# Moving the square of a spline activation from ScalarE to VectorE

**Profile.** The page is one execution under the profiler, slowest core; times in us unless marked ns, Lnnn a source line. Parts: engine busy times, 40 slices in busy tenths (PEclk is TensorE's granted clock), DMA queues, the critical chain, the costliest instruction groups (busy, mean ns, idle before and its releaser), DMA issues.

```text
span 950.0 us, 12944 instructions
## 1 busy us (share of the span) xinstructions
PE 912.9 (96%) x4626; PEld 742.8 (78%) x4626; DVE 660.2 (69%) x813; ACT 633.2 (67%) x821; POOL 268.2 (28%) x202
## 2 busy tenths in 40 slices
PE   4789999999999999999999979999999999999996
PEld 3678788888888888888888767888888888888884
DVE  7866656555655556555333499988988888898883
ACT  5566664556455554654566688888788787887872
POOL 3454500000010000000054545344334244353223
PEclk9899999999999999999999999999999999999999
DMA  6434313112111211120133220020010010100001
GB/s 188 114 108 119 98 40 106 39 34 63 55 35 34 84 39 56 60 73 1 34 100 92 75 67 1 1 67 0 0 66 0 11 55 0 35 32 0 33 1 37
DMA packets 27511, 48.68 MB, mean 51 GB/s; under 512 B 5312, under 2 KB 8384, under 8 KB 27456
## 3 DMA queue, kind: packets, MB, share of 16 engines
q1 hardware_dynamic: 27456, 48.00, 17.0%
HBM read 36.18 MB, written 9.44 MB: 48 GB/s over the span
## 4 chain that ended last, share of the span: by engine, by line
PE 81%; DVE 10%; issue 4%; ACT 3%; POOL 1%; POOLq 0%; DMA 0%; DVEq 0%; SPq 0%; ACTq 0%
PE acc L1073 19%; PE h_pair L1057 18%; PE acc L1117 18%; PE at_pair L1095 9%; PE h_pair L1095 9%; PE at_pair L999 2%; DVE growth L793 2%; PE at_pair L1018 2%; PE at_pair L1013 2%; PE at_bank L1027 1%; DVE s L884 1%; DVE t L893 1%; DVE s L889 1%; POOL g_lo L513 1%; DVE g L864 1%
## 5 line engine op out<-in xcount | busy, mean ns | idle before, releaser
L513 POOL TENSOR_TENSOR g_lo<-g,g_hi 128x1024 fp32r<-128x1024 f32 x48 | 116.9, 2434 | 231.8 <-DVE t L893 227.3
L864 DVE SCALAR_TENSOR_TENSOR g<-h_pair,t 128x512 f32<-128x512 f32 x96 | 66.4, 692 | 161.4 <-ACT t L618 161.3
L615 ACT ACTIVATE t<-h_pair,half 128x512 f32<-128x512 f32 x96 | 66.0, 688 | 116.2 <-PE h_pair L1057 114.6
L1073 PE MATMUL acc<-g_hi,w_hi 128*128 128x512 f32 x288 | 117.4, 408 | 0.0
L1057 PE MATMUL h_pair<-x_hi,w_hi 128*128 128x512 f32 x288 | 113.3, 393 | 3.2 <-DVE x_lo L857 3.2
L1117 PE MATMUL acc<-g_hi,w_hi 128*128 128x512 f32 x288 | 113.9, 395 | 1.5 <-POOL g_lo L513 1.4
L624 ACT CAST g_hi<-g 128x512 fp32r<-128x512 f32 x96 | 59.6, 621 | 83.2 <-DVE g L864 83.2
L1073 PE MATMUL acc<-g_hi,w_lo 128*128 128x512 f32 x288 | 113.7, 395 | 0.0
L1073 PE MATMUL acc<-g_lo,w_hi 128*128 128x512 f32 x288 | 113.6, 395 | 0.0
L1117 PE MATMUL acc<-g_lo,w_hi 128*128 128x512 f32 x288 | 113.6, 394 | 0.0
L1117 PE MATMUL acc<-g_hi,w_lo 128*128 128x512 f32 x288 | 113.6, 394 | 0.0
(11 more groups left out here) (136 smaller groups left out, 2017.4 us busy)
## 6 DMA issues: line engine op xcount, KB each, us to landing
w_raw<-w SPq DMA_DIRECT2D x32, 384.0 KB, 3.3
f_in<-fC SPq DMA_DIRECT2D x48, 96.0 KB, 2.8
k_in<-kC SPq DMA_DIRECT2D x48, 96.0 KB, 2.5
q_in<-qC SPq DMA_DIRECT2D x48, 96.0 KB, 2.3
mlp_out<-o_sb SPq DMA_DIRECT2D x18, 256.0 KB, 3.1
x_raw<-mlp_out SPq DMA_DIRECT2D x6, 768.0 KB, 4.4
outT<-o_sb SPq DMA_DIRECT2D x18, 256.0 KB, 2.0
v_in<-vC SPq DMA_DIRECT2D x22, 192.0 KB, 2.5
```

Of the source, the lines that this page charges most:

```text
L513: nc.gpsimd.tensor_tensor(g2_lo[r][:, :, :], g2[r][:, :, :], g2_hi[r][:, :, :].bitcast(F32), ALU.subtract).then_inc(lo2_ready, 1)
L615: nc.scalar.activation(t1[n % 2][:, :], h1[n % 2], ACT.Relu, scale=0.5, bias=half[:, :]).then_inc(relu1_ready, 1)
L864: nc.vector.scalar_tensor_tensor(out=g1[n % 2][:, :], in0=h1[n % 2], scalar=1.0, in1=t1[n % 2][:, :], op0=ALU.max, op1=ALU.min).then_inc(g ...
L1073: mm = nc.tensor.matmul(acc[o][:, :], w[:, at:at + P], g[n % R1][:, :], start=(t == 0 and j == 0), stop=(t == TILES - 1 and j == 2))
```

**Starting point.**

| what | value |
|---|---|
| time, median of 3 runs | 951.74 us (950.18 to 952.66) |
| profiled execution: its own time | 951.74 us |
| profiled execution: span of the trace | 950.0 us |
| TensorE (PE) busy in the whole span | 912.9 us (96%) |
| VectorE (DVE) busy | 660.2 us (69%) |
| ScalarE (ACT) busy | 633.2 us (67%) |
| GpSimd (POOL) busy | 268.2 us (28%) |
| busy from 200 to 300 us: PE, DVE, ACT, POOL | 100.00, 55.90, 56.71, 5.15 us |
| busy from 60 to 100 us: PE, DVE, ACT, POOL | 37.46, 25.55, 25.56, 19.18 us |
| busy from 700 to 800 us (layer 2): PE, DVE | 100.00, 87.46 us |

**Task.**

```python
def _moe_ref(x, w_in, w_out):
    h = x @ w_in                       # (3072, 384) @ (384, 2048)
    beta = 1.0
    neg = h <= -beta
    pos = h >= beta
    g = np.where(pos, h, np.where(neg, 0.0, (h + beta) ** 2 / (4.0 * beta)))
    return (g @ w_out).astype(np.float32)   # (3072, 2048) @ (2048, 384)

# x = attention output; x = _moe_ref(x); result = _moe2_ref(x)
# _moe2_ref: the same two products, with a rational function between them
```

**Modification.** ScalarE keeps the relu and drops the square. VectorE makes the square, written as min(t, 1) times t, and joins the pieces by a maximum with h instead of by max(h, 1) and a minimum. For h at or above 1 the first operation yields t, which is no larger than h. The buffers and the semaphores between the operations stay: `s1_ready` is now raised and awaited by VectorE itself.

```diff
             def spline_in(n):
...
                 nc.scalar.activation(t1[n % 2][:, :], h1[n % 2], ACT.Relu, scale=0.5,
                                      bias=half[:, :]).then_inc(relu1_ready, 1)
-                act.wait_ge(relu1_ready, n + 1)
-                nc.scalar.activation(t1[n % 2][:, :], t1[n % 2][:, :], ACT.Square).then_inc(s1_ready, 1)
...
-            def spline_join(n):
+            def spline_square(n):
+                dve.wait_ge(relu1_ready, n + 1)
+                nc.vector.scalar_tensor_tensor(out=t1[n % 2][:, :], in0=t1[n % 2][:, :], scalar=1.0,
+                                               in1=t1[n % 2][:, :], op0=ALU.min, op1=ALU.mult).then_inc(s1_ready, 1)
+
+            def spline_max(n):
                 dve.wait_ge(s1_ready, n + 1)
                 if n >= 2:
                     dve.wait_ge(lo1_ready, n - 1)
-                nc.vector.scalar_tensor_tensor(out=g1[n % 2][:, :], in0=h1[n % 2], scalar=1.0, in1=t1[n % 2][:, :],
-                                               op0=ALU.max, op1=ALU.min).then_inc(g1_ready, 1)
+                nc.vector.tensor_tensor(g1[n % 2][:, :], h1[n % 2], t1[n % 2][:, :], ALU.max).then_inc(g1_ready, 1)
...
-                spline_join(n)
+                spline_square(n)
+                spline_max(n)
```

**Forecast.** The prediction took TensorE to bound the kernel where the change acts. It summed 951.7 + 0 + 0.1 to 0.8 to about 952.1 us, with a range of 950.5 to 954.2 us.

**Effect.** New time over old: 1.0078, so slower.

The changed kernel takes 958.53 us (median of 5 runs, 958.5 to 961.23), the kernel before 952.47 us beside it (5 runs). The ratio is 1.0078, with a 95% interval of 1.0065 to 1.0090. The medians are 6.1 us apart; the ratio, taken over all runs, stands for 7.4 us (6.2 to 8.6).

What follows compares the result with a forecast made beforehand.

Steps and rivals of the forecast that it cites:

- idle time was taken for room: Layer 1, 100 to 500 us: VectorE idles 1.7 us ahead of each of 78 joins, more than the 0.69 us coming in.
- 0.1 to 0.8 us at the one wait ahead of it: Start of layer 1: TensorE's 2.5 us wait for the state addition, behind the query rescaling, was to add 0.1 to 0.8 us.
- the 0: From 100 us on: nothing was to reach TensorE, so this term added 0 us.
- a step of 0.06 us: Chain relu, square, join, cast, remainder: same number of steps and engine crossings, only the middle one grows by about 0.06 us.
- The way to the slow side: Before 100 us: VectorE's backlog beside GpSimd's splitting makes four groups wait 0.7 to 1.2 us more, about 955.5 us; slower: 0.12.

**Why the prediction was wrong.**

**The main cause.** In the first 16 of 96 steps of layer 1 the loop of VectorE and ScalarE had no room left against TensorE, which already waited 2.5 and 0.4 us for VectorE in the kernel before, and the square was put into VectorE's queue just there. In the changed kernel these waits are 3.6 us, near 60 us, and 2.1 us, near 110 us, and a third of 1.4 us stands ahead of step 16; the trace loses 4.05, 1.6 and 1.6 us at them, the first in part by a lower clock of TensorE. With only the 80 squares behind step 15 moved, the time stayed (952.58 us against 951.96, ratio 1.0003). With only those of steps 0 to 3 moved it rose by 3.1 us, with only those of steps 4 to 15 by 4.8 us. What made that stretch tight is GpSimd, which computes the low parts of the weights there and slows VectorE (a scan of four pieces took 2.96 us beside it and 1.60 us without these subtractions): with all squares on VectorE and these subtractions replaced by fills, the kernel took 946.43 us and TensorE waited for VectorE nowhere in the 96 steps once they had begun.

**The step that failed: idle time was taken for room.** The forecast was that 1.7 us of idle ahead of each join, more than the square's 0.69 us, would take the square up, so that nothing would be lost behind 100 us, and 0.1 to 0.8 us at the one wait ahead of it. Measured in the traces were 3.2 us in place of the 0, by the waits near 110 us and ahead of step 16, and 4.05 us in place of the 0.1 to 0.8. Two things are wrong with the step. The figure was a mean from 100 to 500 us, which is taken over 78 joins, and the tight steps are the first 16, which end at 125.5 us. And there the idle ahead of the join, which the profile puts down to ScalarE's t, is VectorE's own delay come back: ScalarE rounds g of one step, then makes the relu of the next, then VectorE joins. If g is late, all behind it is late, and the idle time comes again: 2.57 us ahead of the join of step 2 in the kernel before, 1.90 us ahead of its square in the changed one, the difference being the square that ScalarE no longer makes. Whether there is room is said by another row: does the relu wait for TensorE? ScalarE's waits in the kernel before (total us, times, longest): the first two lines are of 43 to 131 us, which holds 16 relus, the last is of 200 to 300 us, which holds 19:

```profile
ACT g_hi L624 <- DVE g L864: 28.5, 17, 3.8
...
ACT t L615 <- PE h_pair L1057: 1.2, 1, 1.2
...
ACT t L615 <- PE h_pair L1057: 30.0, 14, 3.3
```

From 200 to 300 us the relu waited for TensorE in 14 steps of 19, 30 us in all: there VectorE may be late. From 43 to 131 us it did so once, 1.2 us in all, and ScalarE stood waiting for VectorE for 28.5 us. So little room was left, and time added to this loop puts VectorE further behind TensorE, until TensorE waits. That it need not show at once can be read from the steps: from step 5 to step 12 the changed kernel lost nothing, but the time from the start of a step to the start of its join (now the maximum) grew from 4.6 us (70.14 to 74.78) in step 5 to 9.6 us (107.00 to 116.55) in step 12, against 6.1 and 7.1 us before. Then came the wait of 2.1 us, and the loss.

**The second thing that failed: a step of 0.06 us.** The sum took the square as 0.63 us on ScalarE against 0.69 on VectorE within an unchanged chain. In every other step of that stretch it wasn't in the chain before. VectorE in the kernel before, from 111 us (start, length, operation):

```profile
112.99 2.96 DVE L793 TENSOR_TENSOR_SCAN growth<-growth,ends,zero 128x128 f32<-128x128 f32 x4
115.99 0.17 DVE L797 COPY ends<-growth 128x4 f32<-128x4 f32 x1
116.07 0.69 DVE L864 SCALAR_TENSOR_TENSOR g<-h_pair,t 128x512 f32<-128x512 f32 x1
```

and ScalarE in the same kernel at that time:

```profile
113.29 0.63 ACT L618 ACTIVATE t<-t 128x512 f32<-128x512 f32 x1
```

The square was ready at 113.92 us, while VectorE was in its scan until 115.95: it cost nothing, and the join began without idle. The same steps in the changed kernel:

```profile
118.95 2.96 DVE L791 TENSOR_TENSOR_SCAN growth<-growth,ends,zero 128x128 f32<-128x128 f32 x4
121.94 0.17 DVE L795 COPY ends<-growth 128x4 f32<-128x4 f32 x1
122.02 0.68 DVE L860 SCALAR_TENSOR_TENSOR t<-t 128x512 f32<-128x512 f32 x1
122.74 0.69 DVE L867 TENSOR_TENSOR g<-h_pair,t 128x512 f32<-128x512 f32 x1
```

From the start of the scan to the end of g it is 3.77 us before (116.76 - 112.99) and 4.48 us now (123.43 - 118.95): 0.71 us instead of 0.06. That holds for the odd steps of the first 16, behind the scan or behind the rescaling of the queries. With their squares put back on ScalarE, the even ones left on VectorE, the loss behind step 5 fell from 3.1 to 0.2 us. The even steps' squares are nearly free behind step 5, as their joins waited for the square anyhow.

**The first loss is made in another way.** The even squares alone, with those of the odd steps back on ScalarE, still left TensorE waiting 3.6 us near 60 us, for the state addition that stands behind VectorE's rescaling of the queries. VectorE's operations with both inputs in SBUF become slow beside GpSimd's subtractions: the remainder took 1.34 us before and 1.68 us in the changed kernel, the first operation of the query rescaling 0.68 and 1.22 us. In the kernel before GpSimd had paused for 0.47 us when that operation began; in the changed one it ran through. VectorE in the changed kernel, 50 to 64 us:

```profile
56.84 1.68 DVE L873 TENSOR_TENSOR g_lo<-g,g_hi 128x512 fp32r<-128x512 f32 x1 [0.69 <-ACT g_hi L622]
58.45 1.22 DVE L807 TENSOR_TENSOR q_s<-growth,guess 128x512 f32<-128x512 f32 x1
...
62.45 0.72 DVE L844 TENSOR_TENSOR state<-state,at_bank 64x192 f32<-64x192 f32 x2
```

That it went so well before was in part luck of the run: in the kernel with the squares moved only from step 16 on, that 0.68 us was 1.26 us too. A fair size of the first wait needs runs whose first step began alike. With step 0 at 37.7 us, the state addition ended at 60.8 us without squares in steps 0 to 3 and at 63.2 us with them, so that four squares put it back by 2.4 us, 0.6 each. With step 0 at 39.5 to 39.6 us it ended at 63.22 us without and at 64.95 us with them (the latter with the dead square on ScalarE), 1.7 us later.

The Trainium skill, in "SBUF — State Buffer", section "Who interferes with whom", says that a VectorE instruction with two SBUF inputs contends with a GpSimd instruction that reads SBUF, and not with one that only writes it. The runs agree: remainder and rescaling, four operations of 1.09 to 1.68 us in the changed kernel, took 0.69 us each when the subtraction became a fill, and the maximum, which reads h from PSUM, took 690 to 694 ns in all 96 places.

**What the forecast left out: TensorE's clock.** From step 4 to step 5 the changed kernel needs 12.66 us and the one before 8.61. Less the waits, that is 9.0 and 6.1 us for the same matmuls. The granted clock from 60 to 75 us was 0.77, that is 2 x 0.23 x 15 = 6.9 us at 1.2 GHz instead of 2.4. So against this one trace of the kernel before, 1.1 us of the first loss is the wait, and 3.0 us is what the clock took after it. How much of this the change is to answer for is less certain. Two kernels with the old code up to there had a clock of 0.89 and needed 7.6 and 7.5 us for these matmuls, so that the clock's part is 1.4 to 3.0 us. Against the one of them whose step 0 began as in the changed kernel, at 37.7 us, the loss from step 4 to step 5 is 3.9 us, of which 2.3 us are the longer wait (3.6 against 1.3 us) and 1.6 us the clock. By that pair the wait is the larger part.

**What was right.** Behind step 17 nothing changed (818.5 and 818.6 us to the end of the span), though VectorE went from 56 to 71 us of work per 100; ScalarE's freed 62 us were worth nothing; and with the freed time filled again by a dead square the kernel was no faster (959.91 us). The way to the slow side that the forecast named, VectorE's backlog ahead of 100 us beside GpSimd's splitting, for 955.5 us, was the mechanism that came true, with three waits for VectorE and not four, two of them behind 100 us. It was given too small a chance (0.12 for all slower outcomes) and counted without the clock.

**What stays open.** The three losses in the two traces are 4.05, 1.6 and 1.6 us, less 0.5 us from the start and small shifts, together 6.7. What decides whether a given wait is followed by a fall of the clock was not settled. Nor was it separated how much of the first wait is the squares' own time and how much the shift of VectorE's operations against GpSimd's. Kernels with the squares moved in steps 0 to 3 alone and in steps 4 to 15 alone lose 7.9 us together, more than the whole; their intervals, 2.4 to 4.8 and 3.8 to 7.0 us, also allow 6 to 7, and it wasn't taken further. Each kernel has one trace, so the split of the losses rests on single executions.

**What to carry to other kernels.**

Idle time in front of an operation is room only if what ends it is the engine that sets the pace; if it is a partner in a loop with this operation, it moves along with every delay. Ask it of each stretch by itself, and of the first steps above all, where weights are still prepared and another engine slows this one. Moving work between engines is priced by whether it was hidden at its old place and is hidden at the new one, not by the difference of the two durations.

**What the hardware showed that was not expected.**

- TensorE's clock fell after short waits too, but not after all. In one trace each of eight kernels, its granted clock from 60 to 75 us was 1.00 after a wait of 2.5 us, 0.89 after waits of 1.3, 1.8 and 3.6 us, 0.77 after 3.6, 3.6 and 4.1 us, and 1.00 without a wait. The Trainium skill, "TensorE: Matmul & The Clock Gate", section "What's actually happening", says that the clock follows how busy TensorE has been recently; the longer waits go with the lower figures here, but the wait alone doesn't set them.
- The slowing works in both directions. GpSimd's 48 subtractions of 128x256 had a median of 747 ns in the kernel before and of 850 ns in the changed one, where VectorE has more operations to run beside them.
- With all squares on VectorE and fills in place of GpSimd's subtractions, the kernel took 946.43 us, against 951.71 us for the one before. If moving the squares gains nothing by itself (behind step 15 it gained nothing), the subtractions cost the kernel before 5 us as well. That is an inference, as this kernel with fills was not run.
